# State products of a gated attention: three heads in 120 rows instead of two in 128

### What does this kernel compute?

```python
for t in range(S):
    m_new = np.maximum(f_gate[:, :, t] + m, i_gate[:, :, t])
    f_stab = np.exp(f_gate[:, :, t] + m - m_new)
    i_stab = np.exp(i_gate[:, :, t] - m_new)
    m = m_new
    C = f_stab[..., None, None] * C + i_stab[..., None, None] * np.einsum('bhd,bhe->bhde', vt, kt)
    n = f_stab[:, :, None] * n + i_stab[:, :, None] * kt
    h_tilde = np.einsum('bhde,bhe->bhd', C, qt)
    nq = np.einsum('bhd,bhd->bh', n, qt)[:, :, None]
    y[:, :, t] = sigmoid(o_gate[:, :, t]) * h_tilde / np.maximum(np.abs(nq), 1.0)
h = x @ w_in                 # x: y as 3072 tokens of 320
g = np.where(h >= 1, h, np.where(h <= -1, 0, (h + 1) ** 2 / 4))
x2 = g @ w_out
e = argmax(x2 @ w_gate);  out = gate * (relu(x2 @ w1[e]) @ w2[e])
```

### What was edited?

Heads go in groups of three, (0, 1, 2), (3, 4, 5), (6, 7), in rows 0 to 119, 40 rows a head. A product with the state is three matmuls (123, 123 and 82 columns) instead of four with 82; q for it comes in a second layout, `q3`, by one more DMA a unit, and k by token comes without padding. `new_state` becomes three `scalar_tensor_tensor` over 120 rows, (product times a 0/1 column) + decayed state, each for the heads of one place in their groups, so that C holds zeros outside the diagonal blocks. The zeroing of qT and kT, for which the first loads waited, is gone.

```diff
+HG = 3
+GROUPS = [range(g, min(g + HG, H)) for g in range(0, H, HG)]
+HR = HG * D
...
+    for j in range(HG):
+        c[j * D:(j + 1) * D, C_OWN + j] = 1.0
...
-        kS = [sb1(f"kS{i}", [P, HP, 2, 64]) for i in range(2)]
+        qG = [sb1(f"qG{i}", [HR, len(GROUPS), P]) for i in range(2)]
+        kS = [sb1(f"kS{i}", [P, H * D]) for i in range(2)]
...
-        C = sb1("C", [P, HP, 2, D1])
-        Cb = sb1("Cb", [P, HP, 2, D1])
+        C = sb1("C", [HR, H, D1])
+        Cb = sb1("Cb", [HR, H, D1])
...
-                sp.dma_start(kS[k][:, :, :, :].rearrange("p a b c -> p (a b c)"),
-                             ktok[bass.ds(u * P, P)].rearrange("p a b c -> p (a b c)")).then_inc(qk_in[k], 16)
+                sp.dma_start(qG[k][:, :, :], q3[bass.ds(u, 1)].rearrange("a r g t -> r (a g) t")).then_inc(qk_in[k], 16)
+                sp.dma_start(kS[k][:, :], ktok[bass.ds(u * P, P)]).then_inc(qk_in[k], 16)
...
-            sp.wait_ge(sm["qk_zero"], 4)
...
-            for t_ in qT + kT:
-                pool.memset(t_[:, :, :], 0.0).then_inc(sm["qk_zero"], 1)
...
-                pool.wait_ge(sm["c_ready"], u * 2 + 1)
-                pool.tensor_tensor(Cb[:, :, :, :], C[:, :, :, :],
-                                   bl.rearrange("p (a b) -> p b a", a=2).unsqueeze(3).to_broadcast([P, HP, 2, D1]),
+                pool.wait_ge(sm["c_ready"], u * HG + 1)
+                pool.tensor_tensor(Cb[:, :, :], C[:, :, :], bl[0:HR].unsqueeze(2).to_broadcast([HR, H, D1]),
                                    ALU.mult).then_inc(sm["cb_ready"], 1)
...
-                dve.tensor_tensor(t1[:, :, :].rearrange("p (a b) d -> p a b d", a=2),
-                                  bank_s[:, 0:H * D1].rearrange("p (b a d) -> p a b d", b=HP, a=2),
-                                  bu.rearrange("p (a b) -> p a b", a=2).unsqueeze(3).to_broadcast([P, 2, HP, D1]),
-                                  ALU.mult).then_inc(sm["int_used"], 1)
+                dve.tensor_tensor(t1[:, :, :], bank_s[:, 0:H * D1].rearrange("p (h d) -> p h d", h=H),
+                                  bu.unsqueeze(2).to_broadcast([P, H, D1]), ALU.mult).then_inc(sm["int_used"], 1)
...
-                dc = bank_dc[:, 0:HP * 2 * D1].rearrange("p (a b d) -> p a b d", a=HP, b=2)
+                dc = bank_dc[:, 0:H * D1].rearrange("p (h d) -> p h d", h=H)
                 dve.wait_ge(sm["cb_ready"], u + 1)
-                for half in range(2):
-                    rows = slice(64 * half, 64 * half + 64)
-                    dve.tensor_tensor(C[rows, :, half, :], dc[rows, :, half, :], Cb[rows, :, half, :], ALU.add).then_inc(sm["c_ready"], 1)
+                for j in range(HG):
+                    heads, rows = slice(j, H, HG), slice(0, HR)
+                    dve.scalar_tensor_tensor(C[rows, heads, :], dc[rows, heads, :], cst[rows, C_OWN + j:C_OWN + j + 1], Cb[rows, heads, :],
+                                             ALU.mult, ALU.add).then_inc(sm["c_ready"], 1)
...
-                for i in range(HP):
-                    mm = pe.matmul(bank_s[:, i * 2 * D1:(i + 1) * 2 * D1], qT[k][:, i, :], C[:, i, :, :].rearrange("p a b -> p (a b)"), start=True, stop=True)
+                for g, heads in enumerate(GROUPS):
+                    rows, cols = slice(0, len(heads) * D), slice(heads[0] * D1, (heads[-1] + 1) * D1)
+                    mm = pe.matmul(bank_s[:, cols], qG[k][rows, g, :], C[rows, heads[0]:heads[-1] + 1, :].rearrange("p h d -> p (h d)"), start=True, stop=True)
                 mm.then_inc(sm["int_ready"], 1)
...
-                for i in range(HP):
-                    mm = pe.matmul(bank_dc[:, i * 2 * D1:(i + 1) * 2 * D1].rearrange("p (a d) -> p a d", a=2), kS[k][:, i, :, :].rearrange("p a b -> p (a b)"), pairs[:, i],
-                                   start=True, stop=True)
+                for heads in GROUPS:
+                    cols = slice(heads[0] * D1, (heads[-1] + 1) * D1)
+                    mm = pe.matmul(bank_dc[0:len(heads) * D, cols], kS[k][:, heads[0] * D:(heads[-1] + 1) * D],
+                                   Vpp[:, heads[0]:heads[-1] + 1, :].rearrange("p h d -> p (h d)"), start=True, stop=True)
                 mm.then_inc(sm["dc_ready"], 1)
```

### What did one profiled run look like?

How to read it: one execution, slowest core, us unless ns; L and a number is a source line. 1 busy time by engine, 2 the same in 40 slices (tenths; PEclk the granted TensorE clock), 3 DMA queues, 4 the chain that set the end, 5 groups by cost and what they waited for, 6 DMA issues and landing times.

```text
span 859.7 us, 17314 instructions
## 1 busy us (share of the span) xinstructions
PE 780.5 (91%) x5858; PEld 758.6 (88%) x5858; DVE 622.0 (72%) x986; ACT 404.1 (47%) x651; POOL 317.1 (37%) x300
## 2 busy tenths in 40 slices
PE   2799999999999999999999999915799999999994
PEld 1788999999999999999999999905799999999994
DVE  5564978888888879898888885544866777777750
ACT  3023444444444444444444444404666666766751
POOL 3351543434353444534343444414041423322111
PEclk9999999999999999999999999966899999999998
DMA  7952222222222222222222200037754335527200
GB/s 201 291 145 68 70 83 68 82 67 83 67 90 76 92 75 98 78 89 67 82 67 82 67 15 16 1 100 254 217 197 144 124 91 188 169 94 214 111 20 4
DMA packets 37033, 89.21 MB, mean 104 GB/s; under 512 B 6421, under 2 KB 18009, under 8 KB 35586
## 3 DMA queue, kind: packets, MB, share of 16 engines
q1 hardware_dynamic: 33106, 79.63, 29.6%
q0 software_dynamic: 3888, 9.08, 3.7%
HBM read 103.56 MB, written 9.33 MB: 131 GB/s over the span
## 4 chain that ended last, share of the span: by engine, by line
PE 68%; DVE 13%; issue 8%; ACT 4%; DMA 3%; DVEq 0%; POOL 0%; SPq 0%; POOLq 0%; ACTq 0%
PE bank L1249 15%; PE bank L1261 15%; PE bank L1438 13%; PE bank L1386 7%; PE bank L1205 3%; DVE W L858 3%; PE bank L1400 3%; PE bank L1221 3%; PE bank L1196 2%; DVE w_l L1051 2%; PE bank L1212 2%; ACT w_h L715 1%; DVE u_t L929 1%; PE bank L1277 1%; DVE g_l L935 1%
## 5 line engine op out<-in xcount | busy, mean ns | idle before, releaser
L507 POOL TENSOR_TENSOR g_t<-u_t,r_t 128x512 f32<-128x512 f32 x96 | 135.3, 1410 | 276.9 <-ACT u_t L642 276.9
L637 ACT ACTIVATE r_t<-bank,neg 128x512 f32<-128x512 f32 x96 | 66.1, 688 | 212.2 <-PE bank L1249 210.8
L1261 PE MATMUL bank<-wo_h,g_h 128*128 128x328 f32 x384 | 127.2, 331 | 1.2 <-DVE g_l L935 1.2
L1261 PE MATMUL bank<-wo_h,g_l 128*128 128x328 f32 x384 | 120.3, 313 | 0.0
L1261 PE MATMUL bank<-wo_l,g_h 128*128 128x328 f32 x384 | 119.9, 312 | 0.0
L929 DVE TENSOR_SCALAR u_t<-bank 128x512 f32<-128x512 f32 x96 | 65.5, 682 | 66.2 <-ACT r_t L637 40.6
L573 POOL DMA_INDIRECT out_x<-ob,idx_tok x31 | 38.4, 1238 | 180.2 <-ACT ob L751 176.6
L642 ACT ACTIVATE u_t<-u_t,half 128x512 f32<-128x512 f32 x96 | 69.5, 724 | 53.0 <-DVE u_t L929 53.0
L858 DVE TENSOR_TENSOR_SCAN W<-W,cst 128x512 f32<-128x512 f32 x48 | 79.0, 1648 | 2.2 <-DMA W<-decays 2.2
L1249 PE MATMUL bank<-xT_h,wi_h 128*128 (+1 forms) x384 | 78.1, 285 | 1.6 <-issue 1.6
L1438 PE MATMUL bank<-w_h,h_h 128*128 128x320 f32 x248 | 78.1, 315 | 1.1 <-DVE h_l L1071 1.1
(11 more groups left out here) (213 smaller groups left out, 1994.3 us busy)
## 6 DMA issues: line engine op xcount, KB each, us to landing
raw<-in_w SPq DMA_DIRECT2D x12, 1280.0 KB
W<-decays SPq DMA_DIRECT2D x24, 512.0 KB, 4.6
raw<-in_w SPq DMA_DIRECT2D x12, 1024.0 KB
raw2n<-in_w SPq DMA_DIRECT2D x7, 1280.0 KB
raw1n<-in_w SPq DMA_DIRECT2D x7, 1024.0 KB
kS<-in_ktok SPq DMA_DIRECT2D x24, 256.0 KB
raw<-in_w SPq DMA_DIRECT2D x24, 256.0 KB
qT<-in_qt SPq DMA_DIRECT2D x48, 80.0 KB
```

What stands on the lines that cost most here:

```text
L507: pool.tensor_tensor(g_t[p % 2][:, :], u_t[p % 2][:, :], r_t[p % 2][:, :], ALU.add).then_inc(sm["g_done"], 1)
L637: act.activation(r_t[p % 2][:, :], bank_h[p % 2][:, :], ACT.Relu, bias=neg1[:, 0:1]).then_inc(sm["r_done"], 1)
L1261: mm = pe.matmul(bank_acc[tt][:, 0:DL], l[p % 4][:, c], r[:, f, :], start=f == 0 and a == 0, stop=f == NT1 - 1 and a == 2)
```

### What were the times without the change?

| | |
|---|---|
| median of 3 runs | 857.29 us (857.03 to 858.01) |
| profiled execution | 861.71 us, its span 859.7 us |
| PE (TensorE) busy | 780.5 us, 91% |
| DVE (VectorE) busy | 622.0 us, 72% |
| ACT (ScalarE) busy | 404.1 us, 47% |
| POOL (GpSimd) busy | 317.1 us, 37% |
| granted TensorE clock, mean | 0.975 |

### What happened to the run time?

The kernel now needs 0.67% less time.

The changed kernel takes 851.96 us (median, 850.46 to 853.21) where the kernel before takes 857.65 us (857.03 to 858.30): a ratio of 0.9933, 95% interval 0.9914 to 0.9952, or about 5.7 us less (4.1 to 7.4).

A forecast was written before the change was run, and what follows sets the result against it. The prediction took TensorE to set the pace, busy some 40.7 of 41.2 us a block. Savings of 5.3 (blocks), 1.5 (prologue) and 0.5 us (first loads) sum to 7.3 us, giving 850.0 us, range 845.5 to 853.5.

The forecast's parts named there:

- 5.3 us for the blocks: Dense blocks: shorter products to the state save about 0.5 us a block, 5.3 us over 11 blocks.
- 1.5 for the prologue: Prologue: four state products, 6.9 us together on the chain, lose a quarter, 1.7 us, less about 0.2 for the longer addition.
- 0.5 for the first loads: Kernel start: memsets holding back the first loads (1.92 us) go; decays share DMA engines with those loads, counted 0.5 us.
- a pass of 123 columns costs little more than one of 82: State products on TensorE: 123 columns at the same 0.11 us a pass, so about 0.23 us less in each product.
- savings ahead of a turn of x become idle time, savings behind it stay: Blocks: products from the state save nothing, except perhaps 0.05 us; products to the state count, about 0.5 us a block.
- what follows on the chain is TensorE: this saving stays: Blocks, behind the turn of x: TensorE follows each product to the state, so its saving of about 0.23 us stays.
- the longer addition of the state costs nothing: New state on VectorE: three additions, 0.9 us instead of 0.68, free after the second unit's, with 2.49 us idle behind it.
- The way to a slower kernel that was feared: Masked additions as slow as den's operation: 1.5 us more a unit on VectorE, clamps delayed, 866 us; slower given 0.04.

### Why was the prediction right in direction and size, and where a step was off?

The forecast was 850.0 us (845.5 to 853.5), the median 851.96 us: 5.7 us faster instead of 7.3. Its three terms missed in both directions, and that they partly cancelled is luck: 5.3 us for the blocks, where the traces show 3.8 (11 times 0.35) to 4.2; 1.5 for the prologue, where they show 1.93; 0.5 for the first loads, which no run shows.

**Main cause.** The change takes passes out of TensorE, which sets the pace of the dense blocks, and about a third of what was taken out there was on the path. The four state products of a block got shorter by 0.98 us and the block by 0.35 (41.16 to 40.81 us); over the ten block lengths from the first block's turn of x to the last's the traces differ by 4.15 us. In the prologue, where passes take about twice as long and all four products are on the chain, it is 1.93 us. Together 6.1 us, against 5.7 measured (4.1 to 7.4). This agreement is loose: the two profiled executions differ by 3.1 us more, and none of that is traced to the change. With spare passes of 0.36 us put back between the first unit's turn of x and the second's, a block grew by 0.22 us. With the like put back in the other half of the block it did not grow at all (285.66 us for seven blocks, 285.67 without them), and on one chip the two took 854.85 and 850.53 us.

**Right: a pass of 123 columns costs little more than one of 82.** Said: 0.23 us less in each product. Measured: 0.93 to 0.72 us from the state, 0.85 to 0.57 us to the state. The trace prices a pass by its load as much as by what it streams: 16 passes with 41 columns take 1.71 us, 0.107 each, 8 with 82 columns 0.85, 0.106 each (those from the state 0.116), and those that load 80 columns instead of 128 and stream 82 take 0.07. The Trainium skill, page "TensorE: Matmul & The Clock Gate", section "LDWEIGHTS (loading the stationary operand)", has the load's time go with the columns of the stationary operand, not its rows, at P/1.2 ns: an estimate of 107 ns for 128 columns and 67 ns for 80. The trace agrees with both, by the 0.106 and 0.07 us of the products to the state.

**Right for the first unit, wrong for the second: savings ahead of a turn of x become idle time, savings behind it stay.** Said: the two products to the state count, the two from the state hardly do (perhaps 0.05 us), about 0.5 us a block. The first unit's product to the state saved 0.28 us, and the way to the second turn became 0.27 us shorter (20.38 to 20.11). Of the 0.21 us saved ahead of the second turn, 0.08 arrived behind it: with spare passes back in just these two products, 0.14 and 0.22 us, the halves grew by 0.15 and 0.08 us. The 0.21 us ahead of the first turn became idle time, as said. But the second unit's product to the state, 0.28 us shorter, brought nothing either.

**The step that was off: "what follows on the chain is TensorE: this saving stays", for the second unit.** Behind its product to the state the chain before does run through TensorE for some 4 us, but then it goes to VectorE's scan, which makes the next unit's decays (W), and the scan is held by GpSimd. GpSimd issues two indirect DMAs (1.0 us each, besides gaps) behind its last addition of the block, then makes the next unit's values and its first addition, and the scan ends 1.08 us behind that addition in both kernels. Reaching the scan sooner only stretched it: 3.13 us instead of 2.46 for that one, 1.22 where it starts with GpSimd idle. In the first block length of the same two traces, which has no such DMAs and no routing yet, the half behind the second unit's turn gained 0.40 us instead of 0.08. With the two DMAs issued ahead of the last addition, the changed kernel took 842.05 us and the kernel before, moved likewise, 852.39: the same change was then worth 10.3 us and 0.72 us a block. The move shifts the DMAs' transfers too; that GpSimd's order is what counts rests on the scan's end, which follows GpSimd's addition wherever it was held. That the scan and GpSimd's additions hold each other up fits the Trainium skill, page "SBUF — State Buffer", section "Who interferes with whom": a VectorE instruction with two inputs in SBUF contends with a GpSimd instruction that reads SBUF. The scan (W and a constant) and the addition are such a pair, and the trace agrees: 1.22 us without, 3.13 with GpSimd beside it.

**Right: the longer addition of the state costs nothing.** Said: 0.9 us instead of 0.68 on VectorE, with 2.49 us idle behind it. Measured: 0.80 us, with 2.18 us idle behind it. The way to a slower kernel that was feared, three additions as slow as the scalar_tensor_tensor on den (0.65 us for 8 elements), did not come: the three run at 0.32 us each. Its price was misread. The 0.65 us is a wait for GpSimd: the operation ended 0.02 to 0.05 us behind a GpSimd addition in every one of the 21 units traced in the blocks, and took 0.17 us in the prologue with GpSimd idle. The masked additions are not held so: 0.80 us at 230.36 beside a GpSimd addition (230.10 to 231.59 us), 0.81 in the prologue with none. They read the product from PSUM and only the decayed state from SBUF as a tensor, while den's operation reads both its tensors from SBUF. That fits the same section of the page "SBUF — State Buffer" of the Trainium skill, by which it is the second SBUF input that contends.

**Under-sized: the prologue.** Said 1.5 us, found 1.93. The two products to the state fell by 0.55 and 0.54 us, more than the quarter counted, since the third group loads 80 columns; those from the state fell by 0.43 us each. Spare passes put back there moved the first dense matmul by 1.39 us against the first product, about what they cost (1.42).

**Not shown: the earlier first loads.** Said 0.5 us. The first product began 0.44 us earlier, but with the zeroing put back it began at 26.74 us and without it between 24.98 and 26.89 in five kernels.

### What carries over to other kernels?

When an engine is busy nearly all the time, cut the block at the points where it still waits and price a saving by the piece it falls in; here half of the saved work lay in a piece that another engine held. An instruction's price read beside another engine's work may be that engine's: den's operation cost 0.65 us there and 0.17 alone. A wait that names VectorE may be GpSimd's: look at what else ran during the instruction ahead of it, and whether its end follows its own start or the other engine's end. Making heads share more rows pays twice over once such a hold is gone, so look for that first: moving two DMA issues alone gave 6.0 us to the old kernel and the two together 16.4 us.

### What was not expected of the hardware?

- A scan of 128x512 takes 1.22 us where it starts with GpSimd idle, and then GpSimd's addition beside it takes 1.84 us instead of 1.28. Where GpSimd's instructions are under way and follow each other closely, the scan takes 2.46 or 3.13 us. From 120 to 480 us its mean rose from 1604 to 1786 ns with the change, and is 1370 ns with the DMAs moved as well.
- Sixteen passes of the first dense matmul take 3.75 us instead of the 1.91 of later ones until some point of the first block. The factor of two is that between TensorE's levels, 1.2 and 2.4 GHz, though the granted clock reads 1.00 on both sides. TensorE had been busy almost without a gap for 9 us when they got short in the kernel before, for 4 in the changed one. The point was about 80 us in both traces without the change and between 72 and 78 us in the six with it. From the first dense matmul to the first turn of x it took 19.58 us in the kernel before (71.01 to 90.59) and 17.89 in the changed one (68.64 to 86.53). In the other traces it was 19.57 us in the one without the change, 17.65 to 17.97 us in four with it, and 19.73 in the fifth, the changed kernel with the DMAs moved. So the change doesn't always bring it. Whether it makes it likelier, or the executions differ so by themselves, stays open; these 1.69 us aren't in the 6.1 us above.
